# The second MLP's first product, made by Strassen's scheme from seven block products

**Profile.** One profiled execution on the slowest core, in us unless ns is written; L12 is line 12 of the kernel. 1 busy time (PEld: TensorE's weight loads), 2 busy tenths in 40 slices (PEclk: granted clock), 3 DMA queues, 4 the chain that ended last, 5 costly groups with the idle time before them and its releaser, 6 DMA issues.

```text
span 884.6 us, 15449 instructions
## 1 busy us (share of the span) xinstructions
PE 875.3 (99%) x6105; PEld 818.8 (93%) x6105; DVE 523.9 (59%) x1074; ACT 359.6 (41%) x987; POOL 144.3 (16%) x167
## 2 busy tenths in 40 slices
PE   8999999999999999999999999999999999999998
PEld 6899999999999999999999999999999999999996
DVE  6754555445545523233345986786876876776774
ACT  6653445335434422222223534534433443443433
POOL 6779001001100000000599400000000000000000
PEclk9999999999999999999999999999999999999999
DMA  9981157016701100110333310010000100000001
GB/s 317 340 190 66 60 164 163 9 33 188 162 14 60 50 1 32 41 36 31 124 120 99 115 36 3 35 36 1 37 37 0 37 1 1 36 1 1 36 0 37
DMA packets 25464, 60.86 MB, mean 69 GB/s; under 512 B 2224, under 2 KB 5424, under 8 KB 25392
## 3 DMA queue, kind: packets, MB, share of 16 engines
q1 hardware_dynamic: 22656, 50.70, 16.4%
q0 software_dynamic: 2736, 9.18, 5.7%
HBM read 50.43 MB, written 9.44 MB: 68 GB/s over the span
## 4 chain that ended last, share of the span: by engine, by line
PE 98%; DVE 1%; ACT 0%; issue 0%; POOL 0%; POOLq 0%; ACTq 0%
PE ps L596 46%; PE ps L625 23%; PE ps L644 23%; PE ps L541 1%; PE ps L522 1%; PE ps L499 1%; PE ps L471 1%; PE ps L526 1%; PE ps L493 1%; PE ps L514 0%; PE ps L559 0%; PE ps L563 0%; PE ps L554 0%; DVE ps L866 0%; DVE x L949 0%
## 5 line engine op out<-in xcount | busy, mean ns | idle before, releaser
L596 PE MATMUL ps<-xh,wi_hi 128*128 128x384 f32 x768 | 260.5, 339 | 0.6 <-issue 0.2
L596 PE MATMUL ps<-xh,wi_lo 128*128 128x384 f32 x768 | 258.0, 336 | 0.0
L596 PE MATMUL ps<-xl,wi_hi 128*128 128x384 f32 x768 | 257.3, 335 | 0.0
L596 PEld LDWEIGHTS ps<-xh,wi_hi 128*128 128x128 f32 x768 | 144.2, 188 | 6.7 <-DVE xl L982 0.5
L596 PEld LDWEIGHTS ps<-xl,wi_hi 128*128 128x128 f32 x768 | 144.2, 188 | 4.0
L596 PEld LDWEIGHTS ps<-xh,wi_lo 128*128 128x128 f32 x768 | 144.1, 188 | 0.0
L763 ACT ACTIVATE gh<-rem 128x384 fp32r<-128x384 f32 x96 | 50.5, 526 | 213.3 <-PE ps L644 142.0
L994 DVE TENSOR_TENSOR ps<-ps,fn 128x384 f32<-128x384 f32 x96 | 54.3, 565 | 134.0 <-ACT fn L752 133.9
L625 PE MATMUL ps<-gh,wo_hi 128*128 128x384 f32 x384 | 130.6, 340 | 0.0
L625 PE MATMUL ps<-gl,wo_hi 128*128 128x384 f32 x384 | 128.5, 335 | 0.0
L625 PE MATMUL ps<-gh,wo_lo 128*128 128x384 f32 x384 | 128.4, 334 | 0.0
(11 more groups left out here) (119 smaller groups left out, 1063.3 us busy)
## 6 DMA issues: line engine op xcount, KB each, us to landing
qk<-qkx_in SPq DMA_DIRECT2D x20, 512.0 KB, 5.2
wi_raw<-w_in_in SPq DMA_DIRECT2D x32, 256.0 KB, 4.8
wo_raw<-w_out_in SPq DMA_DIRECT2D x8, 1024.0 KB, 8.7
qkd<-qkf_in POOLq DMA_DIRECT2D x9, 640.0 KB, 7.9
vb<-vx_in SPq DMA_DIRECT2D x20, 256.0 KB, 3.5
y_between<-stage SPq DMA_DIRECT2D x6, 768.0 KB, 4.3
x<-y_between SPq DMA_DIRECT2D x6, 768.0 KB, 4.9
out<-stage SPq DMA_DIRECT2D x18, 256.0 KB, 2.2
```

The source lines that it names most:

```text
L596: mm = MM(ps[:, h_bank(s), 0:NT], w, xx[:, kc, :], start=(n == 0), stop=(n == last))
```

**Timings so far.**

- time, median of 3 runs: 887.01 us
- span of the profiled execution (the profiled execution's own time): 884.6 us
- TensorE matmul busy: 875.3 us, 99%
- VectorE busy: 523.9 us, 59%
- ScalarE busy: 359.6 us, 41%
- GpSimd busy: 144.3 us, 16%
- chain that ended last: PE 98%, of it the `hidden` line 46% and the two contraction lines 23% each
- from 600 to 700 us: PE, VectorE, ScalarE, GpSimd busy: 100.00, 73.84, 42.75, 0.00 us
- granted TensorE clock from 600 to 700 us: 1.00

**Reference program.**

```python
x = attention(q, k, v)        # local (mask |i-j| < 4) plus pooled by four; 4 batches, 8 heads, 576 x 64
x = x as [2304 tokens, 512]
h = x @ w_in                  # first MLP, 512 -> 2048
x = (h - tanh(h)) @ w_out     # 2048 -> 512
h = x @ w2_in                 # second MLP, 512 -> 2048
out = (h * cos(h)) @ w2_out   # 2048 -> 512
```

**Patch.** The second MLP is worked in 3 turns of two tiles (768 tokens) and 8 windows a turn. A window makes two chunks of 128 hidden values for both tiles. The product of its weights (512 x 256, cut into 2 x 2 blocks) and its tokens (512 x 768, cut into 2 x 2) is made by seven block products in place of eight, each of 6 matmuls of 384 columns. The sums of the weights' blocks, with their high and low parts, are made by GpSimd during the attention and stored to DRAM (`w2s`); in the second MLP they are loaded through a ring of 11 slots of 256 KB. The sums of the tokens' blocks are made by GpSimd, their high parts by ScalarE, their low parts by GpSimd. TensorE leaves some partial sums in PSUM and goes on in them; the others are copied by ScalarE and added by VectorE (`add`). The function then works on operands of 768 columns in SBUF. The contraction (`contract2`) runs two windows behind in units of three matmuls, some after each block product (`side_upto`). The output of a turn is six pieces, which go through the same three places of `stage2`.

```diff
+GROUPS7 = 7
+HALF = KC // 2
+TURNS = TILES // 2
+NP = FC // 2
+WINDOWS = TURNS * NP
+WEIGHTS_OF = (0, 2, 3, 4, 5, 6, 1)
+RINGW = 11
+UNITS2 = 2 * NT // P
+PREPS = 2 * NP
+PREP_AT = {u: k for k, u in enumerate((10, 11, 12, 14, 15, 16, 17, 18, 20, 21, 22, 23, 24, 25, 26, 27))}
+LAST = 3
+SIDE_FIRST = KC * LAST
+def side_upto(k):
+    w, i = k // GROUPS7, k % GROUPS7
+    if w < 2:
+        return SIDE_FIRST // 2 * w + min(i + 1, SIDE_FIRST // 2)
+    late = max(0, w - (WINDOWS - 7))
+    inside = (2, 4, 5, 7, 9, 10, 12) if w < WINDOWS - 7 else (2, 4, 5, 7, 8, 9, 11)
+    return SIDE_FIRST + 2 * UNITS2 * (w - 2) - late + inside[i]
...
+        stage2 = at("stage2", 176, [P, 3, DM], F32)
...
+        w2s = nc.dram_tensor("w2_seven", (NP, GROUPS7, P, 2, HALF, P), F32, kind="Internal").ap()
...
+        def out2_bank(j):
+            return (4, 5, 0, 1, 2, 3)[j]
...
             def load_x2(t):
-                sp.wait_ge(xl_done, after(KC * (TILES + t - 2) + KC))
-                sp.wait_ge(y_stored, 16 * (t + 1))
-                i = t % 2
-                sp.dma_start(x[:, :, i * NT:(i + 1) * NT], y[t].rearrange("p (a n) -> p a n", a=KC)).then_inc(x2_ld[i], 16)
+                if t > 0:
+                    sp.wait_ge(x7l_done, after(GROUPS7 * t))
+                for i in range(2):
+                    sp.wait_ge(y_stored, 16 * (2 * t + i + 1))
+                    sp.dma_start(xr[:, i, :, :], y[2 * t + i].rearrange("p (a n) -> p a n", a=KC)).then_inc(xr_ld, 16)
+            def load_wr(k):
+                if k >= RINGW:
+                    sp.wait_ge(c_done, after(k - RINGW + 1))
+                sp.dma_start(wr[k % RINGW][:, :, :, :], w2s[k // GROUPS7 % NP, WEIGHTS_OF[k % GROUPS7]]).then_inc(wr_ld[k % RINGW], 16)
             def store_out(t, j):
-                r0 = (t - TILES) * NT + j * P
-                sp.dma_start(out[r0:r0 + P, :], stage2[:, j, :]).then_inc(stored, 16)
+                sp.wait_ge(ev2_act if j % 2 == 0 else ev2_dve, after(UNITS2 // 2 * t + j // 2 + 1))
+                r0 = t * 2 * NT + j * P
+                sp.dma_start(out[r0:r0 + P, :], stage2[:, j % 3, :]).then_inc(stored[j % 3], 16)
...
+            store_prep(PREPS - 1)
+            while next_store < 5:
...
+            for k in range(RINGW, WINDOWS * GROUPS7):
+                w, i = (k - RINGW) // GROUPS7, (k - RINGW) % GROUPS7
+                if w == 2 and i == 0:
+                    sp.wait_ge(o_done, after(o_last(STEPS - 1)))
+                    load_wo(1, 3, w2_out)
+                    store_y(TILES - 1)
+                if w % NP == 3 and i == 0 and w // NP + 1 < TURNS:
+                    load_x2(w // NP + 1)
+                if w % NP == 2 and w > NP and i < UNITS2:
+                    store_out(w // NP - 1, i)
+                load_wr(k)
+            for j in range(UNITS2):
+                store_out(TURNS - 1, j)
+            for i in range(3):
+                sp.wait_ge(stored[i], 16 * UNITS2 // 3 * TURNS)
...
+            def product(k):
+                w, i = k // GROUPS7, k % GROUPS7
+                bank = 7 if i in (1, 3, 5) else 6
+                if k < 2:
+                    pe.wait_ge(gathered, after(NU))
+                if i == 0:
+                    pe.wait_ge(copied, after(4 * w))
+                elif i == 1:
+                    pe.wait_ge(added, after(3 * w))
+                elif i == 2:
+                    pe.wait_ge(copied, after(4 * w + 1))
+                elif i == 3:
+                    pe.wait_ge(added, after(3 * w + 1))
+                elif i == 4:
+                    pe.wait_ge(copied, after(4 * w + 2))
+                elif i == 5:
+                    pe.wait_ge(copied, after(4 * w + 3))
+                else:
+                    pe.wait_ge(added, after(3 * w + 2))
+                pe.wait_ge(wr_ld[k % RINGW], 16 * (k // RINGW + 1))
+                if w % NP == 0:
+                    pe.wait_ge(x7h_done, after(GROUPS7 * (w // NP) + i + 1))
+                weights, n = wr[k % RINGW], 0
+                for hl, xx in ((0, x7h[i]), (1, x7h[i]), (0, x7l[i])):
+                    if hl == 0 and n and w % NP == 0:
+                        pe.wait_ge(x7l_done, after(GROUPS7 * (w // NP) + i + 1))
+                    for kc in range(HALF):
+                        mm = MM(ps[:, bank, 0:NT], weights[:, hl, kc, :].bitcast(F32R), xx[:, kc, :],
+                                start=(i in (0, 1, 3) and n == 0), stop=(n == 3 * HALF - 1),
+                                skip_group_check=i in (2, 4, 5, 6))
+                        n += 1
+                mm.then_inc(c_done, 1)
+            def contract2(e, j):
+                t, c = e // (2 * NP), e % (2 * NP) + (1 if e % 2 == 0 else -1)
+                first, last = e % (2 * NP) == 0, e == last_of(t)
+                if j == 0:
+                    pe.wait_ge(g2h_done, after(e + 1))
+                    if t == 0:
+                        pe.wait_ge(wo_split, after(FC - 2 + c + 1))
...
+                elif first:
+                    pe.wait_ge(ev2_act if j % 2 == 0 else ev2_dve, after(UNITS2 // 2 * (t - 1) + j // 2 + 1))
+                hi, lo = wo_hi[c // 4][:, c % 4, :], wo_lo[c // 4][:, c % 4, :]
+                cols = slice(j * P, (j + 1) * P)
+                for n, (gg, w) in enumerate(((g2h[e % 4], hi), (g2h[e % 4], lo), (g2l[e % 4], hi))):
+                    if j == 0 and n == 2:
+                        pe.wait_ge(g2l_done, after(e + 1))
+                    mm = MM(ps[:, out2_bank(j), :], gg[:, cols], w, start=(first and n == 0), stop=(last and n == 2))
+                mm.then_inc(o2_done, 1)
+            def beside_products(n):
+                if n < SIDE_FIRST:
+                    contract(STEPS - LAST + n // KC, range(n % KC, n % KC + 1))
+                else:
+                    contract2((n - SIDE_FIRST) // UNITS2, (n - SIDE_FIRST) % UNITS2)
...
+            for s in range(STEPS - LAST):
-                if s == STEPS - 1:
-                    hidden(STEPS + 2)
-            for s in range(STEPS, 2 * STEPS):
-                if s + 3 < 2 * STEPS:
-                    hidden(s + 3)
-                contract(s)
+            hidden(STEPS - 1)
+            done = 0
+            for k in range(WINDOWS * GROUPS7):
+                product(k)
+                for n in range(done, side_upto(k)):
+                    beside_products(n)
+                done = side_upto(k)
+            for n in range(done, SIDE_FIRST + UNITS2 * 2 * WINDOWS):
+                beside_products(n)
...
+            def copy_of(w, which):
+                group = (0, 2, 3, 6)[which]
+                sc.wait_ge(c_done, after(GROUPS7 * w + group + 1))
+                if which == 0:
+                    sc.wait_ge(added, after(3 * (w - 1) + 1))
+                elif which == 1:
+                    sc.wait_ge(added, after(3 * (w - 1) + 3))
+                elif which == 2:
+                    sc.wait_ge(added, after(3 * (w - 1) + 2))
+                else:
+                    sc.wait_ge(g2_done, after(2 * w))
+                dst = (p1_sb[:, :], u2_sb[:, :], p5_sb[:, :], hid[2][:, 0:NT])[which]
+                nc.scalar.activation(dst, ps[:, 7 if which == 2 else 6, 0:NT], ACT.Copy).then_inc(copied, 1)
+            def sine_of_r(e):
+                r = rem[e % 2]
+                sc.wait_ge(r_done, after(e + 1))
+                nc.scalar.activation(r[:, :], r[:, :], ACT.Abs).then_inc(a_done, 1)
+                sc.wait_ge(a_done, after(e + 1))
+                nc.scalar.activation(r[:, :], r[:, :], ACT.Sin, scale=-1.0, bias=half_pi[:, :]).then_inc(f2_done, 1)
+            def g2_hi(e):
+                sc.wait_ge(g2_done, after(e + 1))
+                if e < 2:
+                    sc.wait_ge(h_done, after(STEPS))
+                elif e == 2:
+                    sc.wait_ge(y_stored, 16 * TILES)
+                elif e == 3:
+                    sc.wait_ge(o_done, after(o_last(STEPS - 1)))
+                else:
+                    sc.wait_ge(o2_done, after(o2_count(e - 4, UNITS2 - 1)))
+                nc.scalar.activation(g2h[e % 4][:, :], rem[e % 2][:, :], ACT.Copy).then_inc(g2h_done, 1)
+            def x7_hi(t, i):
+                if t > 0:
+                    sc.wait_ge(c_done, after(GROUPS7 * (NP * t - 1) + i + 1))
+                else:
+                    sc.wait_ge(h_done, after(STEPS - FC))
...
+                nc.scalar.activation(x7h[i][:, :, :], block_of(i), ACT.Copy).then_inc(x7h_done, 1)
+            def evacuate_out2(t, j):
+                sc.wait_ge(o2_done, after(o2_count(last_of(t), j)))
+                if t > 0 or j >= 3:
+                    sc.wait_ge(stored[j % 3], 16 * (2 * t + j // 3))
+                else:
+                    sc.wait_ge(o_done, after(o_last(STEPS - 1)))
+                nc.scalar.activation(stage2[:, j % 3, :], ps[:, out2_bank(j), :], ACT.Copy).then_inc(ev2_act, 1)
...
+                if s == STEPS - AHEAD - 4:
+                    for i in range(GROUPS7):
+                        x7_hi(0, i)
```

(252 more changed lines are left out.)

204 lines of the change are left out of this document (87 added, 117 removed).

**Effect.** Change in run time: +5.5%.

The kernel takes 936.1 us in place of 887.2 us, medians of four runs each (934.3 to 937.9 against 887.0 to 888.5): a ratio of 1.055, 95% interval 1.053 to 1.056. The forecast was 877 us.

The account below looks back on a forecast made before the run. TensorE was taken to set the time in the second MLP: 887 us, less 25 for 144 fewer matmuls, plus 15.5 given back (inner turns 13, thin starting windows 1 to 2, tail 1), about 877 us; range 864 to 886 us.

Parts of the forecast that it names:

- GpSimd's sums and the streamed weights come in time: Second MLP: the prepared weight sums and streamed weights were claimed to arrive in time; no cost was given for them.
- the saving: Second MLP, first product: 1008 matmuls in place of 1152, 144 fewer on the path at 0.174 us, 25 us less.
- the output at the inner turns: Third window at two inner turns: sixth piece waits for third's store, delaying the fourth product; 6 to 7 us each, 13 in all.
- VectorE fits in a window with 2 us to spare: Second MLP windows: VectorE's some 12 us fits in 15.7; two remainders and first add fit about 10 us, some 2 spare.
- 1 us for a longer tail: Forecast term: the longer tail gives back 1 us of the saving.

**Why the prediction was wrong.**

**The main cause.** The forecast was 877 us and the kernel took 936.1. The seven products save what was counted, 25 us, but three groups of waits that came with them cost about three times as much. In the profiled execution TensorE was idle 56 us more than before, and its matmuls took some 21 us more than their count gives (875.3 - 25 = 850 us, against 871.2), in stretches of lower granted clock behind the waits; with the causes taken away it was busy 853.1 us. The largest cost is in the first half of the kernel, in the attention: SyncE issues its DMAs in the order of its program, and the new stores of the prepared weights, which wait for GpSimd's sums, were put ahead of the next loads of queries and keys. TensorE waited 22.7 us for those loads, up to 10.6 us at a time, and ran at the lower clock behind the longest. With the queries' load put ahead of the store, and nothing else changed, the kernel took 908.2 us in place of 936.1: 28 us.

**The step that failed.** The prediction summed only the second MLP and let the preparation of the weights pass with one sentence, that GpSimd's sums and the streamed weights come in time. They did come in time for their reader, the second MLP. What was not asked is who stands behind them in the queues they pass through. The sums wait until the weights have landed and take some 5 us; the store waits for the sums; the queries' load stands behind the store in SyncE's program. At the longest wait the accumulating loads of the attention, which wait for each other (7.0 and 4.0 us in the trace), stood ahead of the sums in GpSimd's program as well. There the queries' load went out 17.2 us after the values' load, and in the kernel before 0.5 us after it.

**Right: the saving.** It was forecast as 144 matmuls of 0.174 us, 25 us. In a kernel without the disturbances (the loads' order put right, six places for the output, GpSimd's work beside the windows left out) a window takes 15.69 us (forecast 15.7) against 16.75 us for the four steps that it replaces: 1.06 x 24 = 25 us.

**Right in mechanism, too small: the output at the inner turns.** The forecast said that the sixth piece waits for the store of the third, and the remainders, the add and the fourth product behind it, 13 us for both turns. The trace shows this chain, with waits of 8.0 and 8.2 us where 6 to 7 were forecast, and the store took 3.2 us in place of 2.2. What was left out is the clock: for some 4 to 4.5 us behind such a wait, matmuls of 512 columns followed each other after 0.43 us in place of 0.23 (granted clock 0.50 from 684 to 689 us). The windows from one add to the next took 26.0 and 25.2 us at these turns, some 10 us more than the usual 15.7 or 15.0, each. With six places for the output the kernel took 916.5 us, 19.6 less than the change.

**Wrong: that VectorE fits in a window with 2 us to spare.** This took VectorE's durations from a stretch in which GpSimd did nothing. They hold where that is so: 0.56 and 0.96 us for operations of 768 columns. Beside GpSimd's operations on SBUF a tensor_scalar took up to 2.1 us and the others up to 2.6 us, and the remainders of one window, which need 6.4 us, took 11.5 us (630.4 to 641.9 in the trace). With GpSimd's work of turns 2 and 3 left out, six of the nine waits for the add vanished, 10.3 us, and the kernel took 919.6 us, 16.5 less than the change; in the profiled run, the fastest of its four, the waits for the attention's loads, which this edit doesn't touch, were 4 us shorter as well, so a part of the 16.5 may be theirs. A further wait of 4.5 us, in the second window, went to 0.5 us when GpSimd's splitting of the second product's weights was left out as well, on top of the other edits: 877.9 became 871.1 us.

The Trainium skill, page "SBUF — State Buffer", section "SBUF: two separate sides", says that VectorE and GpSimd share one pair of SBUF ports, which one instruction holds whole while the other engine's is blocked; it counts VectorE operations with two SBUF inputs, or in a mode that uses two ports, among those that need the pair. The trace agrees: SBUF-only operations grew from 0.56 to 2.1 us, about the length of the GpSimd operation beside them (2.2 and 2.3 us), while VectorE's adds, with one operand in PSUM, took 0.56 us at most, also the 14 of 72 that ran while GpSimd was at work. No run shows in which mode the tensor_scalars ran, which have one SBUF input.

**The sum.** With all of these taken away (GpSimd's share by leaving its work out), the kernel took 871.1 us, where 887 - 25 = 862 was to be hoped for. Of these 9 us, the trace shows 5.9 us as waits in the second MLP: 3.7 us at the third windows of turns 2 and 3, where the output's evacuations stand ahead of VectorE's remainders, the rest in the first two windows. Another 1.8 us is a wait in the attention for values, whose load still stands behind the store of the prepared weights. What the rest is was not tried; the forecast's 1 us for a longer tail was not measured by itself. From there, 871 + 28 for the order of the issues + 20 for the places of the output + 12 to 16 (16.5, with or without 4 for the shorter waits) for GpSimd at the turns + 7 for GpSimd in the second window makes 938 to 942 us, against 936.1 measured: these causes account for the loss to within some 6 us.

**What to carry to other kernels.**

When work is moved to an idle engine and an early stretch, its price is paid by whoever stands behind it in the same program: for each new wait in an in-order queue, list what comes next in it and when that was issued before. Take an engine's durations from a stretch in which its neighbours do what they will do after the change; VectorE's time in SBUF beside a busy GpSimd was up to 3.7 times its time alone. And price a wait of TensorE with the low clock behind it, not by its length alone.

**What the runs showed of the hardware.**

The size of VectorE's slowing was not expected: operations with SBUF operands alone went from 0.56 to as much as 2.1 us and from 0.96 to as much as 2.6 us, while the 14 adds with one operand in PSUM that ran beside GpSimd's work kept their 0.55 us. Behind a wait of 8.0 us TensorE ran at the lower level of clock for some 4.5 us, and behind one of 10.6 us for some 6 us (granted clock 0.50; 0.32 in place of 0.17 us between matmuls of 384 columns).
